# Where the sums and low parts between the experts and the bilinear product are made, and which loads come first

**Profile.** One profiled execution on the slowest core, in us unless ns is written; L12 is line 12 of the kernel. 1 busy time (PEld: TensorE's weight loads), 2 busy tenths in 40 slices (PEclk: granted clock), 3 DMA queues, 4 the chain that ended last, 5 costly groups with the idle time before them and its releaser, 6 DMA issues.

```text
span 834.6 us, 14727 instructions
## 1 busy us (share of the span) xinstructions
PE 814.6 (98%) x5578; PEld 698.9 (84%) x5579; DVE 418.7 (50%) x664; ACT 291.4 (35%) x465; POOL 177.1 (21%) x207
## 2 busy tenths in 40 slices
PE   9999999999999999999999799999999999999996
PEld 8899878888999998888887688888888888888885
DVE  3668698731222234121145978752588742787400
ACT  2234423331222333221234554423455423454210
POOL 2233002202022020202001433311334212433011
PEclk9999999999999999999999899999999999999999
DMA  9999992423031252111132111241121320111011
GB/s 338 341 340 309 309 331 88 152 102 103 1 102 38 63 199 102 50 50 46 55 126 77 38 52 51 69 146 45 50 70 51 100 103 38 64 51 51 13 47 42
DMA packets 51457, 91.88 MB, mean 110 GB/s; under 512 B 8530, under 2 KB 15314, under 8 KB 51410
## 3 DMA queue, kind: packets, MB, share of 16 engines
q1 hardware_dynamic: 41728, 68.47, 24.3%
q0 software_dynamic: 4736, 14.72, 5.5%
q10 hardware_dynamic: 4946, 8.08, 2.9%
HBM read 71.03 MB, written 20.22 MB: 109 GB/s over the span
## 4 chain that ended last, share of the span: by engine, by line
PE 92%; DVE 5%; issue 2%; ACT 0%; POOLq 0%; POOL 0%; DVEq 0%; ACTq 0%
PE bank L470 38%; PE attn L470 32%; PE pair L470 8%; PE bank L1000 3%; PE attn L1027 3%; PE pair L1012 3%; PE pair L1105 2%; PE bank L1039 1%; PE attn L1018 1%; PE bank L977 1%; PE bank L1189 1%; DVE w3T L1286 0%; DVE we_p L1286 0%; PE pair L984 0%; DVE a_sum L1645 0%
## 5 line engine op out<-in xcount | busy, mean ns | idle before, releaser
L470 PE MATMUL attn<-hT,we_p 128*128 128x512 f32 (+1 forms) x672 | 141.7, 367 | 0.0
L470 PE MATMUL bank<-xT,we_p 128*128 128x512 f32 (+1 forms) x672 | 138.3, 366 | 1.3 <-issue 1.3
L470 PEld LDWEIGHTS bank<-xT,we_p 128*128 128x128 f32 x672 | 122.0, 188 | 16.6 <-issue 1.7
L470 PEld LDWEIGHTS attn<-hT,we_p 128*128 128x128 f32 x672 | 121.2, 188 | 14.4
L470 PE MATMUL attn<-wc,gT 128*128 128x512 f32 x576 | 132.4, 390 | 0.2
L470 PEld LDWEIGHTS attn<-wc,gT 128*128 128x128 f32 x576 | 107.9, 188 | 23.8 <-DVE gT L1286 1.5
L1533 DVE SCALAR_TENSOR_TENSOR hT<-bank,hT 128x512 fp32r<-128x512 f32 x56 | 38.7, 691 | 146.1 <-ACT hT L766 146.1
L470 PE MATMUL bank<-yhi,whi 128*128 128x512 f32 x240 | 94.7, 395 | 5.0 <-DVE ylo_loaded L1286 4.3
L470 PE MATMUL bank<-yhi,wlo 128*128 128x512 f32 x240 | 94.2, 392 | 0.0
L766 ACT ACTIVATE hT<-bank 128x512 fp32r<-128x512 f32 x56 | 33.5, 599 | 97.4 <-PE bank L470 97.4
L663 POOL TENSOR_TENSOR w_raw<-a,w_raw 128x256 f32<-128x256 f32 x24 | 23.9, 998 | 181.2 <-DMA w_raw<-in_moe_w_dram 181.1
(11 more groups left out here) (198 smaller groups left out, 1214.1 us busy)
## 6 DMA issues: line engine op xcount, KB each, us to landing
we_raw<-in_moe_w_dram SPq DMA_DIRECT2D x6, 2048.0 KB, 9.4
w_raw<-in_moe_w_dram SPq DMA_DIRECT2D x40, 256.0 KB, 2.8
yT_sorted<-yout ACTq DMA_DIRECT2D x7, 1024.0 KB, 4.9
qkv<-in_q_t_dram SPq DMA_DIRECT2D x24, 256.0 KB, 3.6
qkv<-in_v_dram SPq DMA_DIRECT2D x24, 256.0 KB, 5.7
x_rows<-x_keep SPq DMA_DIRECT2D x24, 256.0 KB, 3.5
qkv<-in_k_t_dram SPq DMA_DIRECT2D x23, 256.0 KB, 5.4
qkv<-in_k_dram SPq DMA_DIRECT2D x20, 256.0 KB, 6.1
```

Of the source, the lines that this page charges most:

```text
L470: i = pe.matmul(out_, left(a), right(b), start=(first and n == 0), stop=(last and n == 2), **kw)
```

**Old kernel.**

| what | value |
|---|---|
| median of 3 runs | 835.85 us (835.83 to 838.46) |
| profiled execution, its own time | 836.3 us |
| its span | 834.6 us |
| TensorE busy | 814.6 us (98%) |
| VectorE busy | 418.7 us (50%) |
| ScalarE busy | 291.4 us (35%) |
| GpSimd busy | 177.1 us (21%) |

**Task.**

```python
state = gamma * state + k v^T ; y = scale * q state      # 4 batches, 8 heads, 768 steps, head size 64
x = y as rows                                            # 3072 tokens x 512
e_idx = argmax(x @ w_gate + modality_bias[modality_id])  # 8 experts
x[mask_e] = gate * (relu(x[mask_e] @ w1[e]) @ w2[e])     # 512 -> 1024 -> 512
a, b = x @ w1, x @ w2                                    # 512 -> 1024
out = (a * b @ w3) @ w_out                               # 1024 -> 1024 -> 512
```

**Change tried.** Four edits come together. (1) The raw weights of the second tile get a place of their own above the experts' hidden tile, are loaded right after the last expert's weights, and GpSimd makes their sums before those of the first tile; the rows that a one-tile window keeps move into unused columns of the hidden tile. (2) T3 is made first, for the first pair by GpSimd and in the place of the loaded block b12; T2 is T3 + B11, and T1 is B22 - T2, made last. The low parts of B21 and T2 are made before and after T1, and the second tile's parts 1 and 2 move from quad 0 to quad 1. (3) At a pair's end VectorE makes the first half's low part ahead of c12. (4) The first k tile is loaded on SyncE's queue after q instead of at the head of ScalarE's, and the filler is 6 matmuls instead of 10 (later 2 instead of 3).

```diff
-    T_COUNT = {T1: 1, T2: 2, T4: 3, T3: 4}
+    T_COUNT = {T3: 1, T2: 2, T4: 3, T1: 4}
-    WARM = 10
+    WARM = 6
...
-        h_rows = r("h_rows", [P, FF])
-        y_rows = r("y_rows", [P, DM])
+        hT_rows = region(at_i + 32 * KB)("hT_rows", [P, 2, KF, BANK])
+        h_rows = hT_rows[:, LO, :, P:2 * P]
+        y_rows = hT_rows[:, LO, 0:KD, 2 * P:3 * P]
...
-        w_raw = (region(at_i)("w_raw0", [P, 7, HF, P]), region(at_i + 15 * KB)("w_raw1", [P, 7, HF, P]))
+        b12 = y_loaded[:, T3, :, :]
+        w_raw = (region(at_i)("w_raw0", [P, 7, HF, P]), region(at_i + 64 * KB)("w_raw1", [P, 7, HF, P]))
...
                 sp.dma_start(qkv[:, b, QT, :], slot_v[QT][b, c, :, :]).then_inc(s_ldq[b], 16)
-                if u:
-                    sp.dma_start(qkv[:, b, KT, :], slot_v[KT][b, c, :, :]).then_inc(s_ldq[b], 16)
+                sp.dma_start(qkv[:, b, KT, :], slot_v[KT][b, c, :, :]).then_inc(s_ldq[b], 16)
...
             stores = need(1)
+            w_load(1)
             sp.wait_ge(s_w1lo, nrun * KD)
             y_load(0, stores)
             sp.wait_ge(s_ixp, total * KD)
             w_load(0)
-            sp.wait_ge(s_yThi, 1)
-            w_load(1)
...
+            w_sums(1)
+            pool.wait_ge(s_yb, 16)
+            pool.wait_ge(s_yl[B22], 16)
+            pool.tensor_tensor(y_raw(T3), y_raw(B22), b12, ALU.subtract).then_inc(s_ysum, 1)
             w_sums(0)
-            w_sums(1)
...
         def _(act):
-            act.dma_start(qkv[:, 0, KT, :], slot_v[KT][0, 0, :, :]).then_inc(s_ldq[0], 16)
...
                 copy(p_one[:, :], bank[n % 2][:, :]).then_inc(s_u1, 1)
-                if n % KF == 0:
-                    act.wait_ge(s_ysum, 4 * (n // KF) + 4)
...
             def bilinear_inputs(run):
                 dve.wait_ge(s_w2lo, run * (KF // 2) + KF // 2)
-                y_sum(0, T1)
+                y_sum(0, T2)
                 y_lo(0, 0)
                 w_lo(0, 0)
-                y_sum(0, T2)
                 y_sum(0, T4)
-                y_sum(0, T3)
                 y_lo(0, 1)
+                y_sum(0, T1)
                 y_lo(0, 2)
                 w_lo(0, 1)
...
                     bilinear(n - 1, 0)
+                if n == 1:
+                    w_lo(1, 1)
+                    w_lo(1, 2)
                 c11(n)
...
                 bilinear(n, 0)
+                g_lo(n, 0)
                 c12(n)
                 bilinear(n, 1)
-                g_lo(n, 0)
                 g_lo(n, 1)
```

More of the change, by code:

```diff
@@ L50, in build @@
     HI, LO = 0, 1
-    B11, B21, B22, T1, T2, T4, T3 = range(7)
+    B11, B21, B22, T3, T1, T2, T4 = range(7)
     A22, A11, A12, S2, S1, S3, S4 = range(7)
@@ L225, in build @@
         r = region(at_r)
-        ylo_loaded = r("ylo_loaded", [P, 3, HF, BANK], F32R)
-        b12 = region(at_r + 12 * KB)("b12", [P, HF, BANK])
-        r = region(at_r + 12 * KB)
+        ylo_loaded = r("ylo_loaded", [P, 4, HF, BANK], F32R)
         p_one = r("p_one", [P, BANK])
         a_sum0 = r("a_sum0", [P, BANK])
-        ylo_summed = r("ylo_summed", [P, 4, HF, BANK], F32R)
+        ylo_summed = r("ylo_summed", [P, 3, HF, BANK], F32R)
         r = region(at_i)
@@ L235, in build @@
         whi0 = r("whi0", [P, 7, HF, P], F32R)
-        wlo1 = r("wlo1", [P, 7, HF, P], F32R)
+        whi1 = r("whi1", [P, 7, HF, P], F32R)
         u_two = r("u_two", [P, BANK])
@@ L242, in build @@
         gT0 = r("gT0", [P, 2, KF, BANK], F32R)
-        whi1 = r("whi1", [P, 7, HF, P], F32R)
+        wlo1 = r("wlo1", [P, 7, HF, P], F32R)
         a21_1 = r("a21_1", [P, HF, P])
@@ L246, in build @@
         wst = ((whi0, wlo0), (whi1, wlo1))
-        y_loaded = region(at_r)("y_loaded", [P, 3, HF, BANK])
-        y_summed = region(at_r + 16 * KB)("y_summed", [P, 4, HF, BANK])
-        w_raw = (region(at_i)("w_raw0", [P, 7, HF, P]), region(at_i + 15 * KB)("w_raw1", [P, 7, HF, P]))
+        y_loaded = region(at_r)("y_loaded", [P, 4, HF, BANK])
+        y_summed = region(at_r + 20 * KB)("y_summed", [P, 3, HF, BANK])
+        b12 = y_loaded[:, T3, :, :]
+        w_raw = (region(at_i)("w_raw0", [P, 7, HF, P]), region(at_i + 64 * KB)("w_raw1", [P, 7, HF, P]))
         assert top[0] <= nc.sbuf_usable_end, (top[0], nc.sbuf_usable_end)
@@ L330, in build @@
         s_metal = sem("s_metal")
-        s_ws = sem("s_ws")
+        s_ws = [sem(f"s_ws{i}") for i in range(2)]
         s_wahi = sem("s_wahi")
@@ L460, in y_op @@
                 return yhi[:, m, :, :]
-            return ylo_loaded[:, m, :, :] if m < 3 else ylo_summed[:, m - 3, :, :]
+            return ylo_loaded[:, m, :, :] if m < 4 else ylo_summed[:, m - 4, :, :]
         def y_raw(m):
-            return y_loaded[:, m, :, :] if m < 3 else y_summed[:, m - 3, :, :]
+            return y_loaded[:, m, :, :] if m < 4 else y_summed[:, m - 4, :, :]
         def product(pe, out_, left, right, first, last, **kw):
@@ L574, in y_load @@
                 sp.dma_start(y_loaded[:, B11, :, :], chunks(2 * p, 0)).then_inc(s_yl[B11], 16)
-                if p:
-                    sp.wait_ge(s_g, 2 * p * KF - 1)
-                sp.dma_start(b12[:, :, :], chunks(2 * p + 1, 0)).then_inc(s_yb, 16)
+                sp.dma_start(b12, chunks(2 * p + 1, 0)).then_inc(s_yb, 16)
                 if p:
@@ L662, in w_sums @@
                     pool.wait_ge(s_q[7], n - 1)
[L663 to L666, removed]
+                pool.tensor_tensor(raw(S1), a21[i][:, :, :], raw(A22), ALU.add).then_inc(s_ws[i], 1)
+                pool.tensor_tensor(raw(S3), raw(A11), a21[i][:, :, :], ALU.subtract).then_inc(s_ws[i], 1)
+                pool.wait_ge(s_ws[i], 4 * (n // 2) + 1)
+                pool.tensor_tensor(raw(S2), raw(S1), raw(A11), ALU.subtract).then_inc(s_ws[i], 1)
                 if n >= 2:
                     pool.wait_ge(s_q[3], n - 1)
-                pool.wait_ge(s_ws, 4 * n + 3)
-                pool.tensor_tensor(raw(S4), raw(A12), raw(S2), ALU.subtract).then_inc(s_ws, 1)
+                pool.wait_ge(s_ws[i], 4 * (n // 2) + 3)
+                pool.tensor_tensor(raw(S4), raw(A12), raw(S2), ALU.subtract).then_inc(s_ws[i], 1)
+            w_sums(1)
+            pool.wait_ge(s_yb, 16)
+            pool.wait_ge(s_yl[B22], 16)
+            pool.tensor_tensor(y_raw(T3), y_raw(B22), b12, ALU.subtract).then_inc(s_ysum, 1)
             w_sums(0)
-            w_sums(1)
             pool.wait_ge(s_metal, 16)
@@ L792, in w_hi @@
                 else:
-                    act.wait_ge(s_ws, 4 * n + W_SUMS[part])
+                    act.wait_ge(s_ws[i], 4 * (n // 2) + W_SUMS[part])
                 if n >= 2:
@@ L860, in one_tile_outward @@
                     act.wait_ge(s_yp, w * KD + 1)
-                    copy(y_rows[:, :], bank[4][:, :]).then_inc(s_y, 2)
+                    copy(y_rows, bank[4][:, :].rearrange("p (d t) -> p d t", d=KD)).then_inc(s_y, 2)
                     with act.If(total > w + 1):
@@ L1152, in one_tile @@
                         for t in range(GT):
-                            i = pe.transpose(bank[half][:, t * P:(t + 1) * P], h_rows[:, half * BANK + t * P:half * BANK + (t + 1) * P], ident)
+                            i = pe.transpose(bank[half][:, t * P:(t + 1) * P], hT_rows[:, LO, half * GT + t, P:2 * P], ident)
                         i.then_inc(s_hp, GT - 1)
@@ L1167, in one_tile @@
                     for d in range(KD):
-                        i = pe.transpose(bank[5][:, d * P:(d + 1) * P], y_rows[:, d * P:(d + 1) * P], ident)
+                        i = pe.transpose(bank[5][:, d * P:(d + 1) * P], hT_rows[:, LO, d, 2 * P:3 * P], ident)
                     i.then_inc(s_yp, KD - 1)
@@ L1536, in y_sum @@
             def y_sum(p, m):
-                if m == T1:
+                if m == T3:
+                    dve.wait_ge(s_yb, 16 * p + 16)
+                    dve.wait_ge(s_yl[B22], 16 * p + 16)
+                    i = tt(y_raw(T3), y_raw(B22), b12, ALU.subtract)
+                elif m == T2:
                     dve.wait_ge(s_yl[B11], 16 * p + 16)
[L1539 to L1542, removed]
                     dve.wait_ge(s_ysum, 4 * p + 1)
-                    i = tt(y_raw(T2), y_raw(B22), y_raw(T1), ALU.subtract)
+                    i = tt(y_raw(T2), y_raw(T3), y_raw(B11), ALU.add)
                 elif m == T4:
@@ L1549, in y_sum @@
                 else:
-                    i = tt(y_raw(T3), y_raw(B22), b12[:, :, :], ALU.subtract)
+                    i = tt(y_raw(T1), y_raw(B22), y_raw(T2), ALU.subtract)
                 i.then_inc(s_ysum, 1)
@@ L1560, in w_lo @@
                 if part == 0:
-                    dve.wait_ge(s_ws, 4 * n + 4)
+                    dve.wait_ge(s_ws[i], 4 * (n // 2) + 4)
                 dve.wait_ge(s_wahi, 3 * n + part + 1)
@@ L1591, in rows_copy @@
                         dve.wait_ge(s_hp, w * KF + (half + 1))
-                        dve.tensor_copy(h_rows[:, half * BANK:(half + 1) * BANK], bank[half][:, :]).then_inc(s_hlo, 1)
```

(10 more changed lines are left out.)

**Outcome.** New time over old: 0.9969, so close to no change.

Over twenty executions of each, the changed kernel takes 834.29 us against 836.66 us, a ratio of 0.9969 (95% interval 0.9960 to 0.9978), 2.4 us less. That is faster by a hair over 0.3%, with less than half of the forecast gain of 5.3 us, and outside the range of 828.2 to 833.2. The profiled execution took 832.99 us (span 831.0) against 836.3 us (span 834.6). One of the changed kernel's twenty executions took 1657.23 us, twice the others; the ratio leaves it out, and what happened in it is not known.

A forecast was written before the change was run, and what follows sets the result against it. TensorE, busy 98% of the span, was taken to bound the kernel. From 835.85 us, 4.6 for the seam, 0.5 for the start and 0.2 for the pair's end were subtracted, giving 830.6 us, range 828.2 to 833.2.

The forecast's parts named there:

- The direction: Whole kernel: faster given 0.90, within 0.3% given 0.07, slower given 0.03.
- TensorE's wait where the experts end and the bilinear product begins: Seam into the bilinear product: factor 2 waits about 0.4 us instead of 4.3, and factor 5 starts 4.6 us earlier.
- the contention: Seam: VectorE's last sum takes 1.74 us beside GpSimd's weight sums, against 1.22 us for the first with GpSimd idle.
- The new wait: Seam: T1, T2's low part and the weights' part 1 keep factor 6 until about 464.6, some 1.9 us after factor 2.
- the clock: Seam: factor 5 comes 4.6 us earlier if the clock stays up, 3.4 us if it falls for part of it.
- The pair's ends: End of a pair: the low part moved ahead is worth 0.2 us at most.
- The start: Kernel start: small table's load issued about 0.45 us earlier and four filler matmuls fewer, counted as 0.5 us gained.
- The rival forecast of the prediction: First units: less filler keeps the clock low, costing 4.5 us; new waits in quads 0 and 1; 839 us, slower given 0.03.

**Why the prediction was wrong.**

**The direction and the main cause.** The kernel became faster for the reason given, TensorE's wait where the experts end and the bilinear product begins. There it was put at 4.6 us, up to factor 5, the fourth product of the first quad. Factor 5 starts 6.18 us after factor 1, against 11.10 us before, 4.9 us less; at the end of the first pair of groups 4.3 us of it are left; 0.37 us went to a new wait for weights in quad 1. It became faster by less than forecast because the shorter filler took some 2.6 us back at the start. The main cause of the gain is that GpSimd's weight sums no longer run beside VectorE's token sums and low parts. With VectorE's new order kept and only those sums put back beside it, the kernel lost 3.2 us (ratio 0.9976 against 0.9938, intervals 0.9961 to 0.9991 and 0.9921 to 0.9954) and the first pair of groups took 81.30 us, where it takes 77.8 us without them there and took 81.99 us in the kernel before. VectorE's new order and the T3 sum taken off it are left with about 0.7 us when undone in this sequence; what the new order gives while GpSimd stays away was not measured by itself. The prediction had read the contention, 1.74 against 1.22 us an operation, and named moving the sums away among its reasons, but gave it no share of the gain. The Trainium skill, in SBUF — State Buffer, section SBUF: two separate sides, says that VectorE with two SBUF inputs and GpSimd share one pair of ports under an exclusive lock held for a whole instruction. The traces agree that each holds the other up: 1.22 becomes 1.75 us on VectorE and 0.73 becomes 1.71 us on GpSimd while both work. With the sums put back, VectorE starts an operation every 1.67 to 1.69 us and GpSimd every 1.68 to 1.78 us, a little less than the 1.14 + 0.70 = 1.84 us that the steps of both alone add up to.

**The new wait and the clock.** The prediction said that factor 6 would wait 1.9 us for the weights' low part; it waits 1.57 us. It left open whether the clock would fall. It does not: the granted clock stays at 1.00 after that wait, where it was 0.50 after 4.29 us of waiting in the kernel before and 0.57, over 466 to 470 us, after 3.18 us with the sums put back.

**The pair's ends: too small.** The low part moved ahead of the last sum was put at 0.2 us at most. The stretch from the first output rows to the end of the last store but one went from 282.07 to 280.94 us, about 0.37 us at each of three ends, 1.1 us. The row to read was the weight load's idle time for gT, 1.5 us over the span, and not the matmul's 0.2 us. In the kernel before:

```profile
L470 PE MATMUL attn<-wc,gT 128*128 128x512 f32 x576 | 132.4, 390 | 0.2
L470 PEld LDWEIGHTS attn<-wc,gT 128*128 128x128 f32 x576 | 107.9, 188 | 23.8 <-DVE gT L1286 1.5
```

A matmul's modelled length (0.39 us) reaches past the start of the next (0.23 us later) and hides part of a wait.

**The start: the step that failed.** The prediction counted a gain of 0.5 us from the shorter filler and the earlier table. The table did come earlier, by more than the 0.45 us of the prediction (used at 4.97 instead of 7.39 us in the profiled executions, second scores 1.6 us earlier). But factor 1 came 1.8 us later, and the shorter filler costs more than it gives. With the filler alone back at 10 and 3 matmuls the changed kernel's ratio is 0.9938 (0.9921 to 0.9954) instead of 0.9969 (0.9960 to 0.9978), 2.6 us faster, about 831.5 us on the scale of the first comparison and inside the predicted range. The earlier table by itself shows no gain: with the full filler the second scores began at 9.97 us with either order of the first loads. With the old order of the first loads put back besides, the gain over the changed kernel was 1.4 us and within the noise. With the filler alone shortened, the kernel before is 1.1 us slower (ratio 1.0013, 1.0002 to 1.0024). So the sign of the filler's cost is shown, and its size lies between about 1 and 3 us. The sum then closes: the two gains behind the start are 4.2 + 1.2 = 5.4 us in the trace with the full filler, whose ratio gives 5.2 us; less 2.6 us for the filler that leaves 2.6 us, against 2.4 us between the measured medians.

**What the filler costs by.** Two things are seen in the traces, and how they share the cost is open. The first is the instruction blocks. The shorter filler takes ten matmul instructions and their weight loads out of TensorE's stream (5578 against 5568 matmuls in the profiles) and so shifts every later one against the 16 KB blocks. From the third group of scores to the first w3 product, the stretch behind the clock's rise, the changed kernel took 91.96 us against 88.70 before, and 88.46 to 89.09 us in the four other traces with thirteen filler matmuls. Three stalls between 20 and 36 us make up 3.5 us of it, against 1.5 us before, and one of 1.0 us stands behind the end of the loop. This last stall, 1.0 to 1.3 us, is in all three traces with the short filler and in none of the others. Ahead of it, stalls of more than 1.1 us are in the changed kernel's trace alone: with the short filler in the kernel before, the stalls at the same places in the stream were 0.37 and 0.26 us in place of 1.53 and 1.36, and the stretch took 89.47 us; with eight loads of 256 KB moved out of the way in the changed kernel they were gone, and it took 87.92 us. The kernel's own loads took 102.2%, 94.2% and 85.8% of the DMA engines' time from 20 to 36 us in these three traces, the order of the stalls, so crowded engines are the likely reason why blocks come late. But TensorE also came later in the second and the third (third group of scores at 16.34 and 14.69 us, against 11.55), and no run keeps that apart.

The second is the clock. The first 32 score matmuls took 1.99 us in two of the three traces with the short filler, and 1.10 to 1.45 us in the four traces with the full one; the next 32 took 1.60 to 1.99 us in three of these four. They also took 1.99 us, which is their length where the granted clock reads 0.50, where the filler had thirteen matmuls but its last ones were short, so it is a matter of the filler's length, of chance, or of both. The rival forecast of the prediction, a clock that stays low through the first units at a cost of 4.5 us, is in part what happened: with the short filler alone in the kernel before, the third group of scores began at 16.34 us against 13.15, 3.2 us later, but in the changed kernel's trace at 11.55. By the lengths of the first matmuls (the granted clock itself reads 1.00 ahead of its first recorded change) the clock rose between about 4 and 16 us from one profiled execution to the next, so one trace does not size this cost. The filler's 1.1 us in the kernel before and 2.6 us in the changed one differ by no more than their noise.

**What to carry to other kernels.**

When VectorE's chain sets the wait, look at what GpSimd does in the same microseconds: moving its sums some 60 us earlier, into a stretch with slack, was worth 3.2 us by the times, and 3.5 of the first pair's 4.2 us in the traces. A wait that lets the clock fall costs twice, so cutting 4.3 us of waiting to 1.9 gained 4.3 us and not 2.4. Do not trim a filler ahead of a stretch that fills the DMA engines by what it saves at the start alone; time it by itself: shortening it by five matmuls cost 1.1 us in one kernel and 2.6 us in the other, where the prediction had counted on a gain.

**What the runs showed of the hardware.**

TensorE seems to run out of instructions. The stall of 1.53 us lies between the first and second matmul of a group with no semaphore between them, in a window where the kernel's own loads took 101.8% of the DMA engines' time and one block of 16 KB went through. With loads moved away and these at 85.8% of the time from 20 to 36 us (102.2% before the move), the stalls between 14 and 90 us were gone, in an execution where TensorE also came there later. Why another stall falls just behind the loop's end was not tried by a run of its own.

The overlap of VectorE and GpSimd slows both: in the kernel before, three of GpSimd's four sums became 1.59 to 1.72 us, from 0.73 us alone, while VectorE worked beside them, and VectorE's 1.22 us became up to 1.75 us. The half clock after a wait lasted for about 5 us of work (465.45 to 470.3 us) in the kernel before, twelve matmuls at some 0.43 us in place of 0.23, at a granted clock of 0.50, although TensorE was busy all that time.
